# Splitting the first feed-forward weight in place, mostly in the first chunk; weights landing in place; a last gate without GpSimd

### What is the reference?

```python
q_rot, k_rot = rotate(q), rotate(k)
scores = scale * q_rot @ k_rot.T                 # 4 x 8 heads, 576 x 576
attn = softmax(scores)
x = (attn @ v)                                   # 4 x 576 x 512
xn = (x - mu) / sqrt(var + 1e-6) * g_ln
x = x + relu(xn @ w_ch1) @ w_ch2                 # 512 -> 2048 -> 512
gate = sigmoid(sum_k conv_w[k] * x[:, s - 4 + k])  # 5 taps along the tokens
out = (gate * (x @ w_val)) @ w_out
```

### Which lines change?

The raw w_ch1 now lands in the place of its own lo part, and the later weights in places of their own that become their hi or lo parts, so no landing waits for a split. w_ch1 is split in sixteen units of 128x512, by columns: four units in the last two attention pairs, twelve in the first eight steps of the first chunk. Late slabs 0 to 5 are asked for in the last two pairs. The q and k of a pair are asked for ahead of the stores. In the last gated block ScalarE writes the newest tap of the convolution while it keeps the rows, VectorE adds the other four for all four tiles, and GpSimd's convolution (L688 to L707) goes away.

```diff
+    if PAIRS - 2 <= pair < PAIRS:
+        steps = after(steps, ("turn", HEAD0, 0), ("w1 unit", 2 * (pair - PAIRS + 2), 0))
+        steps = after(steps, ("turn", HEAD0, 1), ("w1 unit", 2 * (pair - PAIRS + 2) + 1, 0))
...
+UNITS_AT = [1, 2, 1, 2, 1, 2, 1, 2]
 FIRST_CHUNK = [("slab", 0)]
+made, unit = 1, AHEAD
 for kind, n in CHUNK:
     FIRST_CHUNK.append((kind, n))
-    if kind == "up" and n + 1 < SLABS:
-        FIRST_CHUNK.append(("slab", n + 1))
+    if kind == "up":
+        for _ in range(UNITS_AT[n] if n < len(UNITS_AT) else 0):
+            FIRST_CHUNK.append(("w1 unit", unit))
+            unit += 1
+        if n % 2 == 0 or n >= 7:
+            if made < SLABS:
+                FIRST_CHUNK.append(("slab", made))
+                made += 1
...
-ENDING += [("tail conv", BY_POOL), ("tail conv", 0), ("tail sigmoid", 0), ("tail conv", 1), ("tail sigmoid", 1)]
-for k in (0, 1):
-    ENDING += [("tail gated", k), ("tail gated part", k)]
-ENDING += [("tail conv", 2), ("tail sigmoid", BY_POOL), ("tail sigmoid", 2), ("tail gated", BY_POOL), ("tail gated part", BY_POOL),
-         ("tail gated", 2), ("tail gated part", 2)]
+ENDING += [("tail conv", 0), ("tail sigmoid", 0), ("tail conv", 1), ("tail sigmoid", 1), ("tail conv", 2), ("tail sigmoid", 2)]
+ENDING += [("tail gated", 0), ("tail gated part", 0), ("tail gated", 1), ("tail gated part", 1),
+           ("tail gated", 2), ("tail gated part", 2),
+           ("tail conv", 3), ("tail sigmoid", 3), ("tail gated", 3), ("tail gated part", 3)]
...
             for pair in range(PAIRS):
-                if pair and pair + 2 < PAIRS:
-                    load_qk(pair + 2)
...
+                if pair + 3 < PAIRS:
+                    load_qk(pair + 3)
+                if pair == PAIRS - 2:
+                    sp.wait_ge(prepared, prepared_by(PAIRS - 1))
+                    for n in range(3):
+                        land_late(n)
                 if pair > 0:
                     store(pair - 1)
...
+                if pair == PAIRS - 2:
+                    for n in range(3, 6):
+                        land_late(n)
+            sp.wait_ge(scores_ready, UNITS * PAIRS)
+            for n in range(6, FT * DM // SLAB):
+                land_late(n)
             load(0, 1, 0)
             load(0, 1, 1)
-            land_late(2)
             store(PAIRS - 1)
-
-            land_late(3)
             load(0, 1, 2)
-            land_late(4)
...
+            def w1_high(n):
+                raw_part, hi, _, k = w1_units[n]
+                act.wait_ge(w1_landed, 16 * W1_LOADS)
+                act.activation(hi, raw_part, ACT.Copy, scale=g_tile[:, k:k + 1]).then_inc(w1_hi, 1)
...
+            def w1_low(n):
+
+                raw_part, hi, lo, k = w1_units[n]
+                dve.wait_ge(w1_hi, n + 1)
+                dve.scalar_tensor_tensor(out=lo, in0=raw_part, scalar=g_tile[:, k:k + 1], in1=hi.bitcast(F32),
+                                         op0=ALU.mult, op1=ALU.subtract).then_inc(w1_lo, 1)
...
+                act.activation(gate[:, k, :], ps_y[k][:, 0:CH], ACT.Copy, scale=conv_sb[:, k, CONV - 1:CONV]).then_inc(tail_tap, 1)
...
+                for w in range(HALO):
+                    if w:
+                        dve.wait_ge(tail_conv, HALO * k + w)
+                    dve.scalar_tensor_tensor(out=out_, in0=x_t[:, k, :, w:w + SEG], scalar=conv_sb[:, k, w:w + 1],
+                                             in1=out_, op0=ALU.mult, op1=ALU.add).then_inc(tail_conv, 1)
```

More of the change, by code:

```diff
@@ L119 @@
 SLABS = (FT + 2 * KT) * DM // SLAB
-FIRST_SLABS = KT * FF // SLAB
+W1_LOADS = KT * FF // SLAB
+UNIT = 512
+AHEAD = FF // UNIT
+W1_UNITS = AHEAD * KT
 NATIVE = 2
-FIRST_SLAB = 3
-HALVES = 2
+FIRST_LOAD = 3
 WARM = (3, 3)
@@ L136, in act_steps @@
     steps = steps_of(ACT_ORDER, pair)
-    if FIRST_SLAB <= pair < FIRST_SLAB + FIRST_SLABS:
-        steps = after(steps, ("turn", HEAD0, 0), ("slab", pair - FIRST_SLAB, 0))
+    if PAIRS - 2 <= pair < PAIRS:
+        steps = after(steps, ("turn", HEAD0, 0), ("w1 unit", 2 * (pair - PAIRS + 2), 0))
+        steps = after(steps, ("turn", HEAD0, 1), ("w1 unit", 2 * (pair - PAIRS + 2) + 1, 0))
     if pair == PAIRS:
@@ L145, in dve_steps @@
     steps = steps_of(DVE_ORDER, pair)
[L147 to L150, removed]
+    if PAIRS - 2 <= pair < PAIRS:
+        steps = after(steps, ("turn", TAILS, 0), ("w1 unit", 2 * (pair - PAIRS + 2), 0))
+        steps = after(steps, ("turn", TAILS, 1), ("w1 unit", 2 * (pair - PAIRS + 2) + 1, 0))
     if pair == PAIRS - 2:
@@ L188 @@
 CHUNK += [("down", FT - 1)] + [("keep", k) for k in range(KT)]
+UNITS_AT = [1, 2, 1, 2, 1, 2, 1, 2]
 FIRST_CHUNK = [("slab", 0)]
+made, unit = 1, AHEAD
 for kind, n in CHUNK:
     FIRST_CHUNK.append((kind, n))
-    if kind == "up" and n + 1 < SLABS:
-        FIRST_CHUNK.append(("slab", n + 1))
[L196 to L199, removed]
-ENDING += [("tail conv", BY_POOL), ("tail conv", 0), ("tail sigmoid", 0), ("tail conv", 1), ("tail sigmoid", 1)]
-for k in (0, 1):
-    ENDING += [("tail gated", k), ("tail gated part", k)]
-ENDING += [("tail conv", 2), ("tail sigmoid", BY_POOL), ("tail sigmoid", 2), ("tail gated", BY_POOL), ("tail gated part", BY_POOL),
-         ("tail gated", 2), ("tail gated part", 2)]
+    if kind == "up":
[6 more added lines that the diff above has]
+                made += 1
+ENDING = [("tail part", k) for k in range(KT)] + [("tail keep", k) for k in range(KT)] + [("tail value", k) for k in range(KT)]
+ENDING += [("tail conv", 0), ("tail sigmoid", 0), ("tail conv", 1), ("tail sigmoid", 1), ("tail conv", 2), ("tail sigmoid", 2)]
+ENDING += [("tail gated", 0), ("tail gated part", 0), ("tail gated", 1), ("tail gated part", 1),
+           ("tail gated", 2), ("tail gated part", 2),
+           ("tail conv", 3), ("tail sigmoid", 3), ("tail gated", 3), ("tail gated part", 3)]
 ENDING += [("tail project", n) for n in range(KT)] + [("tail out", d) for d in range(KT)]
@@ L211, in at_least @@
         engine.wait_ge(sem, value)
-def like(landed, part):
-    return landed.rearrange("p (a b) -> p a b", b=part.shape[-1])
 def program(nc, qk, v, cos, sin, ident, g_ln, w_ch1, w_ch2, w_val, conv_w, w_out, out):
@@ L226, in sb @@
             return ctx.enter_context(nc.sbuf_tensor(name, shape, dt))
-        w1 = [sb(f"w1_{part}", [P, KT, FF], F32R) for part in ("hi", "lo")]
+        w1_hi_part = sb("w1_hi", [P, KT, FF], F32R)
+        with ExitStack() as landing:
+            w1_raw = landing.enter_context(nc.sbuf_tensor("w1_raw", [P, KT, FF], F32))
+        w1 = [w1_hi_part, sb("w1_lo", [P, KT, FF], F32R)]
         normed_hi = sb("normed_hi", [P, KT, CH], F32R)
@@ L294, in late @@
             return ctx.enter_context(nc.sbuf_tensor(name, shape, dt))
-        w2 = [late(f"w2_{part}", [P, FT, DM], F32R) for part in ("hi", "lo")]
-        wv = [late(f"wv_{part}", [P, KT, DM], F32R) for part in ("hi", "lo")]
-        wo = [late(f"wo_{part}", [P, KT, DM], F32R) for part in ("hi", "lo")]
+        late_weights = {"w2": FT, "wv": KT, "wo": KT}
+        with ExitStack() as landing:
+            raw_of = {name: landing.enter_context(nc.sbuf_tensor(f"{name}_raw", [P, tiles, DM], F32))
+                      for name, tiles in late_weights.items()}
+        lo_of = {name: late(f"{name}_lo", [P, tiles, DM], F32R) for name, tiles in late_weights.items()}
+        hi_of = {name: late(f"{name}_hi", [P, tiles, DM], F32R) for name, tiles in late_weights.items()}
+        w2, wv, wo = ([hi_of[name], lo_of[name]] for name in late_weights)
         h_hi = late("h_hi", [P, 2, CH], F32R)
@@ L305, in program, with slabs @@
         ps_ring = [ctx.enter_context(nc.psum_tensor(f"ps_ring{n}", [P, 512], F32)) for n in range(2)]
-        def slabs(dram, halves, step):
-            hi, lo = halves
+        def slabs(dram, name):
             view = dram.rearrange("(t p) n -> p t n", p=P)
[L310 to L318, removed]
+            step = SLAB // DM
+            return [tuple(x[:, n:n + step, :] for x in (view, raw_of[name], hi_of[name], lo_of[name]))
+                    for n in range(0, late_weights[name], step)]
+        w1_dram = w_ch1.rearrange("(t p) n -> p t n", p=P)
+        w1_units = [(w1_raw[:, k, n:n + UNIT], w1[0][:, k, n:n + UNIT], w1[1][:, k, n:n + UNIT], k) for n in range(0, FF, UNIT) for k in range(KT)]
+        late_slabs = slabs(w_ch2, "w2") + slabs(w_val, "wv") + slabs(w_out, "wo")
         head_tok = [x_tok[:, 0, :], x_tok[:, 1, :], spare[:, 3 * SLAB - DM:3 * SLAB]]
@@ L333, in program @@
         v_loaded = [sem(f"v_loaded{n}") for n in range(2)]
-        slab_landed = [sem(f"slab_landed{n}") for n in range(3)]
-        slab_hi = sem("slab_hi")
-        slab_lo = sem("slab_lo")
+        w1_landed = sem("w1_landed")
+        w1_hi = sem("w1_hi_ready")
+        w1_lo = sem("w1_lo_ready")
         cleared = sem("cleared")
@@ L357, in program @@
         stored = [sem(f"stored{n}") for n in range(2)]
-        late_landed = [sem(f"late_slab_landed{n}") for n in range(3)]
```

(102 more changed lines are left out.)

### Where does the old version spend its time?

How to read it: one execution, slowest core, us unless ns; L and a number is a source line. 1 busy time by engine, 2 the same in 40 slices (tenths; PEclk the granted TensorE clock), 3 DMA queues, 4 the chain that set the end, 5 groups by cost and what they waited for, 6 DMA issues and landing times.

```text
span 826.5 us, 13747 instructions
## 1 busy us (share of the span) xinstructions
PE 805.6 (97%) x5408; PEld 708.4 (86%) x5408; DVE 419.5 (51%) x767; ACT 311.8 (38%) x704; POOL 224.4 (27%) x140
## 2 busy tenths in 40 slices
PE   7999999999999989999999999999999999999995
PEld 4666767666676679999999999999999999999995
DVE  4677888878777645335422453135404531353236
ACT  3667777776666623222122211231113112311222
POOL 4887778878855000000000000000000000000022
PEclk9999999999999999999999999999999999999998
DMA  7667777776665053020002100110012000200001
GB/s 198 136 167 189 211 184 172 184 194 181 166 172 148 18 178 128 26 60 18 1 10 67 39 1 1 64 52 1 1 57 60 1 1 29 62 1 0 20 20 39
DMA packets 65199, 67.26 MB, mean 81 GB/s; under 512 B 9840, under 2 KB 52976, under 8 KB 65136
## 3 DMA queue, kind: packets, MB, share of 16 engines
q1 hardware_dynamic: 64704, 65.80, 29.4%
q10 hardware_dynamic: 432, 0.59, 0.2%
HBM read 43.66 MB, written 9.44 MB: 64 GB/s over the span
## 4 chain that ended last, share of the span: by engine, by line
PE 91%; DVE 5%; DMA 2%; issue 1%; ACT 1%; POOL 0%; ACTq 0%; DVEq 0%; POOLq 0%
PE ps_out L798 10%; PE ps_y L867 8%; PE ps_turn L779 8%; PE ps_y L868 8%; PE ps_y L869 8%; PE ps_scores L760 8%; PE ps_h L869 8%; PE ps_h L867 8%; PE ps_h L868 8%; PE ps_ring L869 3%; PE ps_ring L868 3%; PE ps_ring L867 3%; DMA x_tok<-x_scratch 2%; PE ps_turn L774 2%; DVE spare L1262 1%; PE ps_out L811 1%
## 5 line engine op out<-in xcount | busy, mean ns | idle before, releaser
L1206 DVE SCALAR_TENSOR_TENSOR h_lo<-ps_h,h_hi 128x384 fp32r<-128x384 f32 x96 | 53.5, 557 | 292.4 <-ACT h_hi L1021 292.4
L1021 ACT ACTIVATE h_hi<-ps_h 128x384 fp32r<-128x384 f32 x96 | 47.2, 492 | 320.5 <-PE ps_h L869 320.5
L970 ACT ACTIVATE probs<-ps_scores,neg_max 128x576 f32<-128x576 f32 (+1 forms) x160 | 118.2, 740 | 55.6 <-DVE neg_max L1121 55.1
L1121 DVE TENSOR_REDUCE neg_max<-ps_scores 128x1 f32<-128x576 f32 (+1 forms) x160 | 117.2, 748 | 37.6 <-PE ps_scores L760 30.5
L867 PE MATMUL ps_y<-h_hi,w_hi 128*128 128x384 f32 x384 | 130.4, 340 | 0.0
L868 PE MATMUL ps_y<-h_lo,w_hi 128*128 128x384 f32 x384 | 128.9, 336 | 0.0
L867 PE MATMUL ps_h<-normed_hi,w_hi 128*128 128x384 f32 x384 | 128.9, 336 | 0.0
L869 PE MATMUL ps_y<-h_hi,w_lo 128*128 128x384 f32 x384 | 128.8, 335 | 0.0
L869 PE MATMUL ps_h<-normed_hi,w_lo 128*128 128x384 f32 x384 | 128.4, 334 | 0.0
L868 PE MATMUL ps_h<-normed_lo,w_hi 128*128 128x384 f32 x384 | 128.3, 334 | 0.0
L657 POOL TENSOR_TENSOR rstd<-moments,eps 128x1 f32<-128x1 f32 x18 | 3.4, 190 | 409.0 <-DVE moments L1170 408.3
(11 more groups left out here) (142 smaller groups left out, 1311.8 us busy)
## 6 DMA issues: line engine op xcount, KB each, us to landing
raw<-in_qk SPq DMA_DIRECT2D x15, 576.0 KB, 5.3
swapped<-in_qk SPq DMA_DIRECT2D x60, 144.0 KB, 5.8
crossed<-parts SPq DMA_DIRECT2D x28, 288.0 KB, 4.0
x_tok<-x_scratch SPq DMA_DIRECT2D x31, 256.0 KB, 3.2
spare<-in_w_ch SPq DMA_DIRECT2D x13, 512.0 KB, 4.4
out_dram<-spare SPq DMA_DIRECT2D x24, 192.0 KB, 1.9
v_main<-in_v SPq DMA_DIRECT2D x16, 256.0 KB, 3.0
x_scratch<-tokens SPq DMA_DIRECT2D x16, 256.0 KB, 2.3
```

The lines of the kernel that those rows point to most:

```text
L970: act.activation(p[0:rows, h, :].rearrange("p (c n) -> p c n", c=2), ps_scores[h][0:rows, :, 0:NC], ACT.Exp, bias=neg_max[0:rows, par, t, ...
L1021: act.activation(h_hi[:, f % 2, :], ps_h[f % 2][:, 0:CH], ACT.Relu).then_inc(h_hi_ready, 1)
L1121: dve.tensor_reduce(neg_max[0:rows, pair % 2, t, h:h + 1], ps_scores[h][0:rows, :, 0:NC], AX.XY, ALU.max, negate=True).then_inc(max_ready, 1)
L1206: dve.scalar_tensor_tensor(out=h_lo[:, f % 2, :], in0=ps_h[f % 2][:, 0:CH], scalar=0.0, in1=h_hi[:, f % 2, :].bitcast(F32), op0=ALU.max, o ...
```

### How fast was the old version?

| what | before |
|---|---|
| median of 3 runs (range) | 832.08 us (830.74 to 836.48) |
| the profiled execution, its time | 828.38 us |
| its span | 826.5 us |
| PE busy | 805.6 us (97%) |
| VectorE, ScalarE, GpSimd busy | 419.5, 311.8, 224.4 us |
| PE busy in 260 to 300 us | 36.99 of 40 us |
| granted clock, 300 to 330 us | 0.94 |
| granted clock, 800 to 827 us | 0.86 |
| PE's waits for x_scratch in residual (L878), by the waits view | 4.1 us in all, longest 1.9 |
| PE's waits for the lo part of the gated values at the end (L867) | 6.2 us in all, longest 6.0 |
| split of a w_ch1 slab: ScalarE, then VectorE twice | 1.15 us, then 1.27 to 1.37 us each |
| split of a late slab, first chunk: ScalarE, VectorE | 1.04, 1.23 us |
| distance between two "up" evictions in the first chunk | 4.16 us |
| end of the kernel: one round of gate product, hi part, lo part | 1.6 us |
| end of the kernel: last lo part ends | 820.6 us |

### What did the forecast say?

The prediction took TensorE, busy 97% of the span, as the bound. Attention 0, first chunk minus 3 us and end minus 2 us summed to minus 5 us from 832.08, giving 827.0 us, range 823.0 to 832.5.

### Did it help?

Change in run time: -1.3%.

| | before | after |
|---|---|---|
| median (range) of 4 runs each | 834.28 us (830.74 to 836.56) | 822.91 us (822.57 to 823.61) |
| ratio, with 95% interval | | 0.9868 (0.9824 to 0.9913) |
| the profiled execution, its time | 828.38 us | 822.57 us |
| its span | 826.5 us | 820.7 us |

A forecast was written before the change was run, and what follows sets the result against it.

The forecast's parts named there:

- Moving the slabs out of attention should bring nothing: Attention pairs: splitting first-weight slabs there costs TensorE no time, 16.94 us per pair with or without; gain 0.
- Twelve units in the first chunk don't make TensorE wait: First chunk's eight steps: added VectorE work of 3.2 us per step, units 0.7 us each, fits under the 4.16 us step.
- The rival that foretold 837 us: First chunk: units cost 1.3 us, TensorE waits some 0.7 us in eight steps, clock falls; no separate chance given.
- Minus 3 us at the first chunk: First chunk's start: earlier slab requests let token rows land nearly in time, saving 1.91 us idle and about 1.6 us clock loss.
- Minus 2 us at the end: Last gated block: four taps take 2.58 us without GpSimd, not 4.71; end near 818.5 instead of 820.6.

### Why was the prediction wrong about the size, and right about the direction?

**The main cause of the outcome: in the old kernel VectorE's splits of the first weight, made in attention, are held up by GpSimd, and TensorE waits for what queues behind them.** The kernel went from 834.3 to 822.9 us, and this is the largest single part of it: 6.0 us where a trace near the old median divides the gain (below). With the splits put back in attention pairs 3 to 10 and all else as in the new kernel, it took 832.4 us against 822.9: 9.5 us. In that trace a 128x512 split takes 2.04 us on average (up to 2.87), and every one of the eight pairs 18.32 us in place of 16.94. With GpSimd's operations in the old kernel cut to 8 columns and the splits left where they were, each split took 0.73 to 0.74 us and each pair 16.94 to 16.96.

How one holds up the other is regular. In the three traces with the splits in attention and GpSimd at full size, 38 of 48 splits end 0.54 to 0.56 us after the GpSimd operation that was under way, whether they lasted 0.85 or 3.12 us: a split waits for the whole rest of that operation. Maxima, which read from PSUM, took 0.73 to 0.76 us in all of these traces. The Trainium skill, "SBUF — State Buffer", section "SBUF: two separate sides", says that VectorE and GpSimd take one pair of ports as an exclusive lock for a whole instruction, whichever starts first, and that a VectorE instruction with two SBUF inputs needs it against a GpSimd instruction that reads SBUF. The traces agree on the lock: the split reads the raw and the hi part from SBUF. They don't show the order by their recorded starts: in four meetings a split that was recorded 0.00 to 0.16 us behind GpSimd's operation took its 0.73 us, and GpSimd's operation took 3.24 to 3.42 us in place of 2.64, while in two others, 0.07 us behind, the split took 3.12.

How much the splits cost in the old kernel depends on where they meet GpSimd, and that differs between its two traced executions. The second of them (831.66 us, with one wait added at the start, which moved the median by nothing that can be told) is nearer to the old kernel's median of 834.3 than the first (828.38). It compares with the new kernel as follows, in us of span: attention from the second store of tokens to the twelfth 6.0 (and 0.2 before that), last two full pairs -2.6, chunks 1.6, end 3.8; together 9.1 with rounding (829.8 against 820.7). Taking the splits out of attention and paying for the four that went into its last two pairs is thus worth 3.4 us net there, about as much as the new end. The first execution had only 1.4 in attention, most of it in two pairs, which is why so little was to be seen there.

**"Moving the slabs out of attention should bring nothing": wrong, and this is the step that failed.** The term stood at 0 and measured 6.0 us in one execution, 1.4 in the other. It rested on a pair with a slab and a pair without one that both took 16.94 us. The same trace had pairs of 17.59 and 17.58 us with splits in them, each holding a split of 3.12 us where the others took 0.73 to 1.62. TensorE's waits for VectorE's copies there (0.61 and 0.60 us) were in the trace too. The mean of 1.27 to 1.37 us per split was read as a price, although it ran over splits of 0.73 to 3.12 us.

**"Twelve units in the first chunk don't make TensorE wait": right.** A unit took 0.75 us of VectorE there (0.7 estimated), the relu evictions of the steps with units keep their 4.16 us distance, and PE is busy for 25.00 of the 25 us from 305 to 330. The rival that foretold 837 us from TensorE waiting for these units falls.

**Left out: the four units in the last two attention pairs.** The sum gave them nothing. They cost 2.6 us (37.50 us for two pairs against 34.88), seen as four waits of TensorE of 0.43 to 0.87 us; with these units gone and the splits in attention the two pairs took 34.91 again. GpSimd does not hold them up, for each took 0.74 us. In VectorE's order they stand ahead of a maximum and of the tokens that TensorE comes to wait for, in pairs with the layer norm's work. This missed cost and the missed gain in attention work against each other, so it is in part luck that the time lies only just outside the range.

**"Minus 3 us at the first chunk": right for the pair of traces (3.3), too much as a rule.** Putting one slab back ahead of the load of tokens brought a 1.90 us idle time back and cost 1.5 us, 824.4 against 822.9. The other 1.6 us that the prediction counted was TensorE's clock. It fell to 0.66 in one trace after 1.91 us of idle time, and stayed at 1.00 in three others after 1.85, 1.90 and 1.98 us.

**"Minus 2 us at the end": the right mechanism, sized too small.** The sum had four taps at 2.58 us without GpSimd beside them, and they took 2.5. The traces give 3.8 us in all: from the first tap to the last lo part 17.2 us against 19.6, as foretold within 0.3 us; the taps begin 0.9 us earlier after the last relu, which the sum left out by starting at 801.0; and from the last lo part to the end 5.4 us against 5.9. With the old end alone put back the kernel took 827.7 us, 4.8 us more.

**Not foreseen: the wait at the start.** The change also makes GpSimd wait until VectorE has prepared the first pair of heads. Without the wait the last of VectorE's operations for that pair can be caught behind GpSimd's first: in one trace it took 2.79 us in place of 0.62, and the second store of tokens came 4.5 us later. Two of six runs of the new kernel without the wait took 825.9 and 827.3 us, the others 822.4 to 823.5. The median moved by 0.5 us only. In the old kernel the wait changed neither the median by anything that can be told (0.9989, 0.9952 to 1.0026) nor the spread of 10 us.

What stays open: the medians differ by 11.4 us and the slower traced execution of the old kernel explains 9.1 us of span; it lies 2.6 us under the old median. How often each collision happens in the old kernel's unprofiled runs was not measured, and its slowest runs (up to 842.6 us) were not traced. The other order of asking for q and k was never changed by itself, nor were the four units tried in another place.

### What carries over to other kernels?

Look at the shortest and the longest instance of a VectorE operation that reads two SBUF tensors, not at its mean, whenever GpSimd works beside it: a factor of four between them was the sign of such a lock here, and a pair of heads took up to 1.6 us longer for it (18.51 against 16.94) in a kernel whose TensorE is 97% busy. Two equal distances don't show that work is free; take the distances of all repeats, and take a kernel whose runs spread over 1% as one with chance in it, of which a single trace is one draw. Work moved into an engine that takes its operations in order is not free because the engine has room: a unit of 0.74 us ahead of the operation that TensorE needs next cost up to 0.87 us. To put it behind that operation is the obvious next try, not made here.

### What did the runs show of the hardware that was not expected?

- A chance collision can become one that locks in step: with the splits in attention, q and k asked for early and the raw weight in its own place, a split of 2.87 us came in all eight pairs, and the ten runs spread over 1.7 us at 832.4 us, where the old kernel spread over 8 us at 834.5 us. That the earlier loads did it is argued from what GpSimd waits for, not shown by a run of its own.
- The delay hits either side, and always by whole operations: GpSimd's 2.64 us operation took 3.42 us where a 0.73 us split ran inside it (start 95.41 and 95.57 us), and a split of 3.12 us began at 101.69 us, behind a GpSimd operation from 101.62. A start recorded a tenth of a microsecond sooner or later did not tell which side would wait.
- TensorE's granted clock fell to 0.66 (300 to 305 us) after 1.91 us of idle time in one execution and stayed at 1.00 after 1.85, 1.90 and 1.98 us in three others. An idle time's length alone did not tell which.
